# Guards and reciprocals of the softmax sums one step later on VectorE, and 64 keys stored twice

### What does this kernel compute?

```python
# q, k, v: (4, 8, 576, 64) float32; tau = 0.02
scores = (1.0 / np.sqrt(64)) * np.matmul(q, k.transpose(0, 1, 3, 2))
thresh = np.max(scores, axis=-1, keepdims=True) - tau
scores = np.where(scores >= thresh, scores, -1000000000.0)
attn = np.exp(scores - np.max(scores, axis=-1, keepdims=True))
attn = attn / (np.sum(attn, axis=-1, keepdims=True) + 1e-09)
x = np.matmul(attn, v)                   # heads put side by side: (2304, 512)
h = x @ w_in                             # (512, 2048)
x = np.where(h >= 1, h, np.where(h <= -1, 0.0, (h + 1) ** 2 / 4)) @ w_out
h = x @ w2_in
out = (h - np.tanh(h)) @ w2_out
```

### What was edited?

On VectorE the guards (`guard_sum`, +1e-9) and reciprocals (`invert_sum`) of a step's two tiles are no longer done behind that step's masks. They are done in the next step, the guards between its two row maxima and the reciprocals between its two thresholds. The split keys get room for 64 more columns (`S + REM`), and the first 64 keys of the pair's second head are copied there by one more DMA per pair. In the ninth tile the second head's keys 352 to 575 and 0 to 63 then lie in one piece, and one product of 288 columns takes the place of two of 224 and 64, for each of three terms.

```diff
-            halves_odd = sb(att, "halves_odd", [P, 4 * QW + 2 * S], F32R)
+            halves_odd = sb(att, "halves_odd", [P, 4 * QW + 2 * (S + REM)], F32R)
...
         def k_near(p, half):
-            return halves(p)[:, 4 * QW + half * S:4 * QW + (half + 1) * S]
+
+            at = 4 * QW + half * (S + REM)
+            return halves(p)[:, at:at + S + REM]
...
-            def last_queries(p, moved):
+            def last_places(p, moved):
                 for to, rows in ((both_far(p), other(1)), (both_near(p, 1), native(1))):
                     sp.dma_start(to[rows, :, LAST_ONCE_MORE],
                                  both_near(p, 1)[native(1), :, LAST]).then_inc(moved, 16)
+                sp.dma_start(both_near(p, 0)[native(1), :, S:S + REM],
+                             both_near(p, 0)[native(1), :, 0:REM]).then_inc(moved, 16)
...
             def step(b, j):
                 t0 = 2 * j - LEAD
-                if tile_lives(b, t0):
+
+
+                now, last = tile_lives(b, t0), tile_lives(b, t0 - 2)
+                if now:
                     row_max(b, t0)
+                if last:
+                    guard_sum(b, t0 - 2)
+                    guard_sum(b, t0 - 1)
+                if now:
                     row_max(b, t0 + 1)
                     threshold(b, t0)
+                if last:
+                    invert_sum(b, t0 - 2)
+                    invert_sum(b, t0 - 1)
+                if now:
                     threshold(b, t0 + 1)
                     mask(b, t0)
                     mask(b, t0 + 1)
-                    guard_sum(b, t0)
-                    guard_sum(b, t0 + 1)
-                    invert_sum(b, t0)
-                    invert_sum(b, t0 + 1)
...
-                    pe.wait_ge(q_last_moved[p % 2], moves_done(p))
+                    pe.wait_ge(last_moved[p % 2], moves_done(p) // 2 * 3)
...
-                    todo = [(0, 4 * P, ((low,), (high,))),
-                            (1, S, (((0, REM, HALF),),
-                                    ((0, REM + HALF, HALF - REM), (HALF - REM, 0, REM))))]
+                    todo = [(0, 4 * P, (low, high)),
+                            (1, S, ((0, REM, HALF), (0, REM + HALF, HALF)))]
```

More of the change, by code:

```diff
@@ L146, in fused_attention_mlps @@
         q_moved = [[sem(f"q_moved{piece}{par}") for par in range(2)] for piece in range(2)]
-        q_last_moved = [sem("q_last_moved0"), sem("q_last_moved1")]
+        last_moved = [sem("last_moved0"), sem("last_moved1")]
         scores_ready = sem("scores_ready")
@@ L307, in k_near @@
         def k_near(p, half):
-            return halves(p)[:, 4 * QW + half * S:4 * QW + (half + 1) * S]
+            at = 4 * QW + half * (S + REM)
+            return halves(p)[:, at:at + S + REM]
         def both_near(p, which):
-            flat = halves(p)[:, 0:2 * QW] if which else halves(p)[:, 4 * QW:4 * QW + 2 * S]
+            flat = halves(p)[:, 0:2 * QW] if which else halves(p)[:, 4 * QW:4 * QW + 2 * (S + REM)]
             return flat.rearrange("p (n c) -> p n c", n=2).bitcast(F32)
@@ L416, in move_q @@
                     far_queries(p, PIECES[piece], q_moved[piece][p % 2])
-                last_queries(p, q_last_moved[p % 2])
+                last_places(p, last_moved[p % 2])
             def load_chunk(m):
@@ L442, in _ @@
             load_qk(2)
-            last_queries(0, first_last_moved)
+            last_places(0, first_last_moved)
             move_k(1)
@@ L959, in scores @@
                 elif n == 8:
-                    pe.wait_ge(first_last_moved, MOVES)
+                    pe.wait_ge(first_last_moved, 3 * 16)
                 elif i == 0 and p:
@@ L983, in scores @@
                 if i < 8:
-                    todo = [(i % 2, i // 2 * P, ((low,), (high,)))]
+                    todo = [(i % 2, i // 2 * P, (low, high))]
                 else:
-                    todo = [(0, 4 * P, ((low,), (high,))),
-                            (1, S, (((0, REM, HALF),),
-                                    ((0, REM + HALF, HALF - REM), (HALF - REM, 0, REM))))]
+                    todo = [(0, 4 * P, (low, high)),
+                            (1, S, ((0, REM, HALF), (0, REM + HALF, HALF)))]
                 for head, at, keys in todo:
@@ L995, in scores @@
                             k = k_near(par, k_half) if near else k_far[:, par, k_half]
[L996 to L1003, removed]
+                            to, key, width = keys[x]
+                            key -= 0 if near else FAR_KEYS[head].start
+                            last = nc.tensor.matmul(
+                                ps_scores[:, 2 * (t % 2) + x, to:to + width], q,
+                                k[rows, key:key + width],
+                                start=term == 0 and (i < 8 or head == 0),
+                                stop=term == len(SCORE_TERMS) - 1 and (i < 8 or head == 1))
                 last.then_inc(scores_ready, 1)
```

### What did one profiled run look like?

The page is one execution under the profiler, slowest core; times in us unless marked ns, Lnnn a source line. Parts: engine busy times, 40 slices in busy tenths (PEclk is TensorE's granted clock), DMA queues, the critical chain, the costliest instruction groups (busy, mean ns, idle before and its releaser), DMA issues.

```text
span 1079.1 us, 18208 instructions
## 1 busy us (share of the span) xinstructions
PE 1058.9 (98%) x6848; PEld 876.0 (81%) x6848; DVE 649.2 (60%) x1484; ACT 401.6 (37%) x734; POOL 299.5 (28%) x349
## 2 busy tenths in 40 slices
PE   6999999999999999999999999999999999999998
PEld 5676667676799998888888888999898888888886
DVE  6999999999576555445445776634343334334332
ACT  4888888887452323223222322111111111111111
POOL 4767777778761000000000573700000000000000
PEclk9999999999999999999999999999999999999999
DMA  7746455543440000000000131201001001001001
GB/s 143 177 99 127 105 134 127 111 97 77 122 134 1 1 1 1 1 1 1 1 0 1 59 98 59 59 1 30 1 1 30 1 1 39 1 1 40 1 1 40
DMA packets 106727, 51.78 MB, mean 48 GB/s; under 512 B 64912, under 2 KB 102544, under 8 KB 106640
## 3 DMA queue, kind: packets, MB, share of 16 engines
q1 hardware_dynamic: 105456, 50.32, 19.0%
q10 hardware_dynamic: 1184, 0.30, 0.1%
HBM read 30.93 MB, written 4.72 MB: 33 GB/s over the span
## 4 chain that ended last, share of the span: by engine, by line
PE 81%; DVE 14%; issue 4%; ACT 0%; DMA 0%; SPq 0%; DVEq 0%; ACTq 0%
PE ps_h L1098 36%; PE ps_y L1124 36%; DVE neg_max L783 6%; DVE prob L799 5%; PE ps_scores L998 3%; PE ps_o L1077 3%; PE ps_pt L1017 1%; DVE thresh L789 1%; DVE row_sum L807 1%; DVE row_inv L815 1%; PE ps_rem L1023 1%; DMA qk_raw<-in_k_dram 0%; PE ps_rem L921 0%; PE ps_scores L930 0%; DVE x_halves L872 0%
## 5 line engine op out<-in xcount | busy, mean ns | idle before, releaser
L1098 PE MATMUL ps_h<-x_halves,w_late 128*128 128x512 f32 (+1 forms) x1440 | 316.0, 368 | 0.0
L1098 PEld LDWEIGHTS ps_h<-x_halves,w_late 128*128 128x128 f32 x1440 | 263.8, 188 | 36.1
L674 ACT ACTIVATE act_out<-ps_h 128x512 f32<-128x512 f32 (+1 forms) x80 | 44.5, 556 | 330.5 <-PE ps_h L1098 328.9
L1124 PE MATMUL ps_y<-g_hi,w_late 128*128 128x512 f32 (+1 forms) x480 | 146.4, 368 | 0.0
L1124 PE MATMUL ps_y<-w_late,g_hi 128*128 128x512 f32 x432 | 142.3, 390 | 0.0
L830 DVE TENSOR_TENSOR act_out<-ps_h,act_out 128x512 f32<-128x512 f32 (+1 forms) x80 | 51.0, 638 | 144.5 <-ACT act_out L674 144.5
L836 DVE CAST g_hi<-act_out 128x512 fp32r<-128x512 f32 (+1 forms) x160 | 79.7, 498 | 90.3 <-PE ps_y L1124 87.1
L839 DVE TENSOR_TENSOR g_lo<-act_out,g_hi 128x512 fp32r<-128x512 f32 (+1 forms) x160 | 123.4, 771 | 5.5
L667 ACT ACTIVATE act_out<-ps_h,neg_one 128x512 f32<-128x512 f32 (+1 forms) x80 | 51.7, 647 | 192.3 <-PE ps_h L1098 192.3
L490 POOL TENSOR_SCALAR prob<-prob,row_inv 128x576 f32<-128x576 f32 x144 | 105.7, 746 | 57.1 <-DVE row_inv L815 53.4
L624 ACT ACTIVATE expd<-ps_scores,neg_max 128x576 f32<-128x576 f32 x144 | 102.0, 741 | 35.9 <-DVE neg_max L783 35.7
(11 more groups left out here) (98 smaller groups left out, 1624.9 us busy)
## 6 DMA issues: line engine op xcount, KB each, us to landing
w_raw<-in_moe_w_in_dram SPq DMA_DIRECT2D x24, 256.0 KB, 2.9
w_raw<-in_moe_w_out_dram SPq DMA_DIRECT2D x24, 256.0 KB, 3.2
qk_raw<-in_k_dram SPq DMA_DIRECT2D x32, 144.0 KB, 3.3
out_dram<-xy SPq DMA_DIRECT2D x18, 256.0 KB, 3.0
qk_raw<-in_q_dram SPq DMA_DIRECT2D x30, 144.0 KB, 3.6
v_keys<-in_v_dram SPq DMA_DIRECT2D x32, 128.0 KB, 2.4
halves_odd<-halves_odd SPq DMA_DIRECT2D x24, 144.0 KB, 3.3
x_halves<-x_halves SPq DMA_DIRECT2D x21, 144.0 KB, 3.4
```

What stands on the lines that cost most here:

```text
L1098: last = nc.tensor.matmul(ps_h[:, c % 2, 0:width], w_in_block(w, c, kt), x_halves[:, x, kt, 0:width], start=kt == 0 and (w, x) == (0, 0), ...
L1124: last = nc.tensor.matmul(o, stays, moves, start=c == 0 and (w, g) == (0, 0), stop=c == NC - 1 and (w, g) == (1, 0))
```

### How long did it take before?

| | |
|---|---|
| median of 3 runs | 1080.06 us |
| profiled execution, its own time | 1080.86 us |
| its span | 1079.1 us |
| granted TensorE clock | 0.999 |
| busy, share of the span | PE 98%, PEld 81%, DVE 60%, ACT 37%, POOL 28% |
| busy in 80 to 240 us (160 us) | PE 157.1, DVE 156.1, ACT 138.0, POOL 116.8 us |
| busy in 400 to 1079 us (679 us) | PE 674.2, DVE 314.6, ACT 131.4, POOL 64.8 us |

### What did the forecast say?

VectorE, busy without a gap in attention's light steps, was taken to bound them. 8.0 us saved there and 1 us in the last tiles, less 1.5 us returned, made -7.5 us: 1072.6 us, range 1067.5 to 1077.5.

### Faster or slower?

The kernel needs nearly the same time, 0.17% more.

The changed kernel takes 1082.59 us (median of 16 runs, 1081.98 to 1083.45) against 1080.43 us before. The ratio is 1.0017, with a 95% interval of 1.001 to 1.0024. That is 2.2 us slower, where a gain of 7.5 us had been forecast.

What follows compares the result with a forecast made beforehand.

Steps and rivals of the forecast that it cites:

- The first mask should still start some 1.65 us after the first maximum: VectorE's attention step: with the four small operations moved ahead, the first maximum to first mask would still take some 1.65 us.
- The gap in which VectorE seemed to wait for the exponential: VectorE's attention step ahead of the masks: where it mostly waits for ScalarE's exponential, the four small operations were to go.
- The next loop to bind is then mask 0.88, scores 0.75, maximum and exponential 1.65: about 3.28 us: Attention step after the change: this loop would bind at about 3.28 us, so 0.2 us less per light step.
- has the room: TensorE in attention: it could follow a faster VectorE, having waited 11.4 us in 39 places for the masks.
- There TensorE sets the step and moving the guards gives nothing: The 22 places in attention where VectorE waited for scores: TensorE sets the step, and the move gains nothing.
- 1.5 us in all for steps that end on TensorE and a late GpSimd: Counter-term: perhaps 1.5 us returns as more steps end on TensorE and GpSimd is late in the drain.
- The term of 8.0 us: Attention after the ramp: about 40 light steps, each 0.2 us shorter on VectorE, 8.0 us saved.
- The product saved in the ninth tile: The 16 last tiles: one product less per term, at most 0.1 us each where TensorE binds, say 1 us in all.
- The late normalisation as the way to a slower kernel: Reciprocals about 1.7 us later delay GpSimd, transposes and mask buffers: 0.15 us in 50 steps, 1087 us; slower chance 0.06.

### Why the prediction missed

What was forecast was 7.5 us faster; what came is 2.2 us slower (1082.59 against 1080.43 us).

**The main cause** is that the four small operations, moved from behind the two masks to in front of them, put off the second mask. It starts 2.55 us after the step's first maximum, and 2.37 us before the change. The second mask frees score banks for TensorE, and a first maximum comes only after the scores of that tile, the rest of TensorE's step and the next scores. So the way from one first maximum to the second mask, and from there to the first maximum two steps on, is a loop. Its first piece is VectorE's, its second TensorE's. Before the change a pair of steps shows 2.38 us and 4.64 us, together 7.02 (start us, us, instruction; the next first maximum starts at 181.68 us):

```profile
174.66 1.42 DVE L783 TENSOR_REDUCE neg_max<-ps_scores 128x1 f32<-128x576 f32 x2
...
177.04 0.81 DVE L799 SCALAR_TENSOR_TENSOR prob<-ps_scores,thresh,expd 128x576 f32<-128x576 f32 x1
```

After it a pair shows 2.55 us and 4.64 us, together 7.19 (the next first maximum starts at 183.24 us):

```profile
176.05 0.76 DVE L787 TENSOR_REDUCE neg_max<-ps_scores 128x1 f32<-128x576 f32 x1 [0.26 <-PE ps_scores L1008]
...
178.60 0.81 DVE L803 SCALAR_TENSOR_TENSOR prob<-ps_scores,thresh,expd 128x576 f32<-128x576 f32 x1
```

TensorE's piece is 4.62 to 4.66 us in the plain pairs that set the pace, in every kernel below, so the loop grows by what VectorE's piece grows. It is longer where TensorE has more to do, about 5.0 us with a ninth tile and the old keys and 4.8 with the new. Five kernels and the one before line up on VectorE's piece ("new keys" have the first 64 keys stored twice; a light step is one in which VectorE waits for nothing, taken from first mask to first mask):

| kernel | first maximum to second mask | two steps of the loop | light step | nine steps | median |
|---|---|---|---|---|---|
| before, old keys | 2.37 us | 7.01 us | 3.48 us | 32.55 us | 1080.1 to 1080.4 us |
| order of the change, old keys | 2.55 us | 7.19 us | 3.40 us | 33.26 us | 1086.0 us |
| order of before, new keys | 2.36 us | 7.01 us | 3.48 us | 32.18 us | 1077.5 us |
| changed, without guards, new keys | 2.44 us | 7.07 us | 3.35 us | 32.40 us | 1078.9 us |
| changed (new keys) | 2.55 us | 7.19 us | 3.40 us | 32.88 us | 1082.6 us |
| changed, reciprocals between the masks, new keys | 2.63 us | 7.25 us | 3.42 us | 33.15 us | 1084.4 us |

With the same keys the times rise with the distance, while the light step does not order them. With new keys the changed order costs 32.88 - 32.18 = 0.70 us in nine steps, or 5.6 us in 72 steps; the medians say 5.1 us. With old keys it costs 0.71 us in nine steps, and 5.9 us by the medians. The new keys give 2.5 us back.

**"The first mask should still start some 1.65 us after the first maximum" failed, and that is why the kernel became slower.** The gap in which VectorE seemed to wait for the exponential was taken as long enough for four operations. There was no gap at all. Before the change two maxima of 0.67 us each and two thresholds of 0.30 us together already filled the 1.63 us from 181.68 to 183.31 us (the line is of the kernel before):

```profile
183.01 0.34 DVE L789 TENSOR_SCALAR thresh<-neg_max,tau_eff 128x1 f32<-128x1 f32 x2
```

After the change the guards put off the second maximum by 0.12 us, and the thresholds shared their place with the reciprocals, together 0.36 us (184.70 to 185.06). The first mask came at 1.82 us. It did not wait for its exponential, which had started at 0.79 us and took about 0.75 us.

**"The next loop to bind is then mask 0.88, scores 0.75, maximum and exponential 1.65: about 3.28 us" named the wrong loop, and that is why nothing was gained.** That loop runs through the first mask and one step. When the first mask came 0.07 us earlier and the second 0.08 us later, the kernel took 1084.4 us and not 1082.6, so it is not the first mask that binds. The loop through the second mask took 7.01 us for two steps, while VectorE's own work for them was 2 x 3.48 = 6.96 us. By these figures less work on VectorE alone could save about 0.05 us in a pair of steps (an estimate), and not the 0.2 us in each light step. That TensorE "has the room", since it waited 11.4 us in 39 places for masks, failed with it: those waits are part of the loop, and they grew to 17.2 us.

**"There TensorE sets the step and moving the guards gives nothing" failed in its sign.** Where TensorE sets the step, VectorE's piece between first maximum and second mask is still inside the loop. Operations behind the second mask ran beside TensorE's work; ahead of it they are on the path. They cost the loop nothing while behind, and 0.18 us in front. The forecast had set aside 1.5 us in all for steps that end on TensorE and a late GpSimd; the order alone cost 5 to 6 us.

**The term of 8.0 us, 0.2 us less in each of 40 light steps, failed in size and in number.** A light step fell by 0.08 us (3.48 to 3.40). The count of light steps came from the 22 waits for scores that the kernel before shows. A step that shows no wait can be close to one: the alternating steps took 3.53 and 3.48 us, 0.05 us over VectorE's 6.96. After the change the same two take 3.79 and 3.40, so the light step's gain is taken back in the next step.

**The product saved in the ninth tile was right in kind and too small in the sum.** It was put at 1 us; with the order of before, the 64 keys stored twice gained 2.5 us (1077.54 against 1080.07). In the two steps of nine that hold a ninth tile, the steps fell from 3.90 to 3.71 and from 4.16 to 3.97 us, from first mask to first mask. Each ninth tile loses three products; its scores take 0.87 us and not 1.04 in the chain of waits. The Trainium skill, TensorEngine Tiling (Array Packing), Key Properties, says that different tiles can run matmuls in parallel. The trace of the kernel before agrees: products on the two halves of TensorE's rows start together (both at 184.19 us). That a product more on one half lengthens the tile because the other half cannot share it is argued from this, not shown by a run.

**The late normalisation as the way to a slower kernel was not what happened.** Its example, 0.15 us lost in 50 steps, is 7.5 us, which makes 1087.6 and not 1087 us. The kernel did become slower, but by another way. With the 64 keys stored twice, the old order, and the normalisation held until 1.85 us behind the next first maximum, it took 1078.04 us, 0.5 us more than without the hold. One trace after the change does show a single late transfer: a step of 4.41 us that ends at 79 us, where it was 3.51 before and is 3.62 to 3.63 in the later rounds of the changed kernel. GpSimd's later splits let the transfer of the far keys be issued at 66.42 us and that of the queries at 71.41. TensorE's loads for the scores then idled 0.69 us. The issues in the queue, and TensorE's weight loads, after the change:

```profile
66.42 2.58 SPq L389 DMA_DIRECT2D k_far<-x_halves  x2
...
71.41 2.93 SPq L396 DMA_DIRECT2D x_halves<-x_halves  x4
```

```profile
76.68 0.18 PEld L1008 LDWEIGHTS ps_scores<-x_halves 64*128 64x128 f32 x1 [0.69 <-issue]
```

Before, they were issued at 65.32 and 70.54 us:

```profile
65.32 1.32 SPq L387 DMA_DIRECT2D k_far<-x_halves  x2
...
70.54 2.57 SPq L394 DMA_DIRECT2D x_halves<-x_halves  x4
```

That this transfer is what the wait was for is read from the order of events, not shown by a run. At about 0.8 us it is a small part of what the order cost.

### What carries over to other kernels?

Two engines that hand a double buffer to and fro form a loop over two steps. Find the instruction that releases the other engine (here the second mask) and add up what stands ahead of it: work behind it can be free even on an engine that is busy nearly throughout, and work moved ahead of it was paid in full here (0.18 us a loop). A gap beside a wait has to be measured before it is filled; here the engine already had 1.63 us of work in the 1.63 us. Before counting what a shorter engine saves, compare its own work with the loop: 6.96 us against 7.01 left 0.05. And a change in two parts is tried part by part: one half was worth 2.5 us, and the other cost 5 to 6.

### What did the runs show of the hardware?

- Small 128x1 operations on VectorE, put between work of other tiles, followed each other every 0.06 us (after the change: two guards in 183.91 to 184.03, two reciprocals in 184.82 to 184.95). Put directly behind the masks and guards whose results they need, they were about 0.10 us apart (before the change: two guards in 184.79 to 184.99, two reciprocals in 184.99 to 185.18). So four of them took about 0.14 us less, though their reported durations are 0.14 to 0.17 us each. A light step became shorter by 0.08 us, 3.48 to 3.40. The Trainium skill, VectorE: DVE Perf Modes, The DRAIN you can't avoid, says that the next operation does not start until the pipe is empty, and that one that is not held starts earlier. This trace shows the second: the guard starts at 183.91 us, 0.09 us before the maximum's reported end (183.24 + 0.76). How much of the difference between 0.10 and 0.06 us is the wait itself was not separated.
- The granted TensorE clock was 0.50 (1.2 GHz, against 2.4) in 15 to 25 us of the changed kernel's profiled run, after a stretch of 10 to 15 us in which TensorE was busy 3.40 of 5 us; before, it was busy 4.07 us there and the clock stayed at 1.00. Busy time alone does not tell it: with the reciprocals between the masks TensorE was busy 3.24 us in 15 to 20 us, and the clock stayed at 1.00 too. The lower clock isn't the cause of the result: the first mask of its fifth step came at 27.23 us, 0.7 us earlier than before the change, and runs of it with a mean clock of 1.0 took 1082.2 to 1083.5 us.
